# GpSimd's row transfers ahead of its weight splits, and the next rows turned ahead of the first product

**Profiler page.** How to read it: one execution, slowest core, us unless ns; L and a number is a source line. 1 busy time by engine, 2 the same in 40 slices (tenths; PEclk the granted TensorE clock), 3 DMA queues, 4 the chain that set the end, 5 groups by cost and what they waited for, 6 DMA issues and landing times.

```text
span 680.8 us, 14880 instructions
## 1 busy us (share of the span) xinstructions
PE 605.3 (89%) x4126; PEld 492.3 (72%) x4127; DVE 439.8 (65%) x1014; ACT 185.1 (27%) x241; POOL 404.3 (59%) x274
## 2 busy tenths in 40 slices
PE   3888874799999999999999469999999999999593
PEld 3676653688888888888888347888888888888482
DVE  3877857559879999978999564544543454543331
ACT  2687742022231222224314300022024200233220
POOL 1136413393798449798986811663576771669961
PEclk9999995899999999999999659999999999999797
DMA  9899970488466235566564511432434541246610
GB/s 209 221 288 295 245 227 31 157 310 276 155 223 231 77 134 181 168 217 213 208 220 153 159 33 32 155 123 85 168 127 154 190 146 63 104 155 214 229 47 39
DMA packets 81997, 113.33 MB, mean 166 GB/s; under 512 B 30553, under 2 KB 48985, under 8 KB 81840
## 3 DMA queue, kind: packets, MB, share of 16 engines
q1 hardware_dynamic: 67616, 86.00, 40.3%
q0 software_dynamic: 7840, 24.64, 10.4%
q10 hardware_dynamic: 6512, 2.30, 1.3%
HBM read 94.05 MB, written 20.08 MB: 168 GB/s over the span
## 4 chain that ended last, share of the span: by engine, by line
PE 75%; DVE 8%; issue 5%; DMA 4%; ACT 3%; POOL 2%; POOLq 1%; ACTq 1%; DVEq 0%; SPq 0%
PE b L1151 20%; PE b L1153 20%; PE b L1152 20%; PE b L1173 5%; PE b L1146 2%; PE b L1075 2%; PE b L1053 2%; POOL wl L460 2%; DMA out<-y,sidx 1%; DMA ring<-in_moe_w 1%; PE b L1063 1%; DVE kT L731 1%; DVE xrow L742 1%; DMA cap_i<-in_capacity 1%; ACT wh L662 1%
## 5 line engine op out<-in xcount | busy, mean ns | idle before, releaser
L460 POOL TENSOR_TENSOR wl<-ring,wh (+1 forms) x128 | 302.7, 2395 | 31.1 <-ACT wh L662 26.4
L662 ACT CAST wh<-ring 128x1024 f32 (+1 forms) x112 | 113.2, 1048 | 394.7 <-PE b L1153 301.2
L1151 PE MATMUL b<-wh,xTh 128*128 x320 | 131.5, 411 | 5.6 <-DVE xTl L894 3.8
L1151 PE MATMUL b<-wh,hTh 128*128 x320 | 130.7, 409 | 1.2 <-DVE hTl L909 1.2
L1153 PE MATMUL b<-wl,xTh 128*128 x320 | 127.8, 399 | 0.0
L1152 PE MATMUL b<-wh,xTl 128*128 x320 | 127.7, 399 | 0.0
L1153 PE MATMUL b<-wl,hTh 128*128 x320 | 127.2, 398 | 0.0
L1152 PE MATMUL b<-wh,hTl 128*128 x320 | 127.1, 397 | 0.0
L963 DVE SCALAR_TENSOR_TENSOR unread<-b,gates,wg_rows 128x512 f32<-128x512 f32 x144 | 99.3, 746 | 0.0
L879 DVE TENSOR_SCALAR h<-b 128x512 f32<-128x512 f32 x80 | 55.5, 697 | 55.7 <-PE b L1153 54.4
L918 DVE TENSOR_SCALAR sidx<-b 128x1 int32 (+1 forms) x38 | 6.2, 162 | 115.2 <-PE b L1153 60.0
(11 more groups left out here) (170 smaller groups left out, 646.8 us busy)
## 6 DMA issues: line engine op xcount, KB each, us to landing
ring<-in_moe_w SPq DMA_DIRECT2D x128, 512.0 KB, 3.3
vin<-in_v SPq DMA_DIRECT2D x72, 64.0 KB, 4.2
x<-xrow POOLq DMA_DIRECT2D x18, 256.0 KB, 5.5
out<-zeros SPq DMA_DIRECT2D x18, 256.0 KB
qin<-in_q SPq DMA_DIRECT2D x6, 512.0 KB, 6.7
kin<-in_k SPq DMA_DIRECT2D x6, 512.0 KB, 6.3
wg_rows<-in_moe_w_gate ACTq DMA_DIRECT2D x1, 2048.0 KB, 7.4
qin<-in_q SPq DMA_DIRECT2D x2, 384.0 KB, 5.6
```

What stands on the lines that cost most here:

```text
L460: nc.gpsimd.tensor_tensor(low, src, high.bitcast(F32), ALU.subtract).then_inc(wl_here, 1)
L662: nc.scalar.copy(dst, ring[:, i % RING]).then_inc(wh_here, 1)
L1151: nc.tensor.matmul(dst, high, weights(wh, *wt), start=start, stop=False)
```

**Old kernel.**

| | before |
|---|---|
| times of 3 runs | 684.64, 685.4, 685.54 us, median 685.4 |
| span of the profiled execution | 680.8 us |
| TensorE busy | 605.3 us, 89% of the span |
| GpSimd busy | 404.3 us, of which splits (L460) 302.7 us, 2.4 us each |
| VectorE / ScalarE busy | 439.8 / 185.1 us |
| TensorE busy in 145 to 350 and in 415 to 630 us | 100% of each stretch |
| TensorE's granted clock in 630 to 664 us | 0.85 of full; 1.00 in 415 to 630 us |
| matmuls of an expert product, spacing | 0.43 us from 643 to 648 us, 0.23 us after it |

**Task.**

```python
x = attention(q, k, v)                      # (2304, 512)
# mixture 0: top-1 expert, gate times a sigmoid of a second gate
for e in range(E):
    mask = e_idx == e
    h = np.maximum(x[mask] @ w1[e], 0.0)
    out[mask] = gate_w[mask, None] * eom[mask, e, None] * (h @ w2[e])
# mixture 1: top-1 expert of that output, capacity 576 tokens for an expert
h = np.maximum(np.einsum('ecd,edf->ecf', disp, w1), 0.0)
y = np.einsum('ecf,efd->ecd', h, w2)
out[i] = gate_w[i] * y[expert_idx[i], pos[i]]   # for the tokens kept
```

**Patch.** In each step GpSimd now issues the scatter and the gather first and does the whole split after them; the cut of the split in the middle (`middles`) is gone. Mixture 1 scatters tile g-2 in step g, as mixture 0 did, and its last two tiles go out from `xg` and `h` as they do in mixture 0. TensorE turns the rows of tile g+2 ahead of the first product of tile g+1, and VectorE writes the next gather's index ahead of `hidden_low`.

```diff
@@ -120,7 +120,6 @@
 
         pieces = sb("pieces", [P, NTAB])
 
-        middles = sb("middles", [P, NTAB])
         schedule = [sb(f"schedule{m}", [P, NTAB], I32) for m in range(2)]
 
         ring = sb("ring", [P, RING, PIECE])
@@ -468,9 +467,8 @@
             def due(m, g):
 
 
-                cuts = pool.value_load(at(schedule[m], g)[0:1, :], min_val=0, max_val=2 ** 24 - 1)
-                lo, middle, hi = pool.snap(cuts % 256), pool.snap(cuts // 256 % 256), pool.snap(cuts // 65536)
-                return lo, middle, hi
+                cuts = pool.value_load(at(schedule[m], g)[0:1, :], min_val=0, max_val=2 ** 16 - 1)
+                return pool.snap(cuts % 256), pool.snap(cuts // 256)
 
             def split(lo, hi):
                 with pool.If(lo < hi):
@@ -556,44 +554,36 @@
                                                  y[:, 0:width], None,
                                                  bounds_check=N - 1, oob_is_err=False).then_inc(y_out[m], 16)
 
-                def step(g, ahead=True, first=False):
-
-
-                    lo, middle, hi = due(m, g)
-                    if first:
-                        scatter(g - behind)
-                    split(lo, middle)
-                    if reached(g, behind) and not first:
-                        scatter(g - behind)
+                def step(g, ahead=True):
+
+                    lo, hi = due(m, g)
+                    if reached(g, 2):
+                        scatter(g - 2)
                     if ahead:
                         gather(g + 3)
-                    split(middle, hi)
-
-                def late_scatter(k):
-
-                    pool.wait_ge(late_rows_here, k + 1)
-                    pool.wait_ge(late_idx_here, k + 1)
+                    split(lo, hi)
+
+                def late_scatter(k, m=m, dst=dst, width=width):
+
+                    pool.wait_ge(late_rows_here, 2 * m + k + 1)
+                    pool.wait_ge(late_idx_here, 2 * m + k + 1)
                     stand_alone(pool)
-                    nc.gpsimd.indirect_dma_start(x2, bass.IndirectOffsetOnAxis(ap=late_idx[:, k:k + 1], axis=0),
-                                                 late_rows[k][:, 0:ROW], None,
-                                                 bounds_check=N - 1, oob_is_err=False).then_inc(y_out[0], 16)
-
-                behind = (2, 1)[m]
+                    nc.gpsimd.indirect_dma_start(dst, bass.IndirectOffsetOnAxis(ap=late_idx[:, k:k + 1], axis=0),
+                                                 late_rows[k][:, 0:width], None,
+                                                 bounds_check=N - 1, oob_is_err=False).then_inc(y_out[m], 16)
+
                 step(0)
-                if m == 0:
-                    step(1)
-                    step(2)
-                with pool.Fori((3, 1)[m], total - 3) as g:
+                step(1)
+                step(2)
+                with pool.Fori(3, total - 3) as g:
                     step(g)
                 step(total - 3, ahead=False)
-                step(total - 2, ahead=False, first=(m == 0))
-                step(total - 1, ahead=False, first=(m == 0))
+                step(total - 2, ahead=False)
+                step(total - 1, ahead=False)
                 if m == 0:
                     pool.wait_ge(lg2_in, 16)
-                    late_scatter(0)
-                    late_scatter(1)
-                else:
-                    scatter(total - 1)
+                late_scatter(0)
+                late_scatter(1)
 
         @block.scalar
         def _(act):
@@ -854,11 +844,7 @@
                 link(nc.vector.tensor_scalar(pieces[:, 1:MT + 1], pace[:, 0:MT], float(done), float(2 * E * PX),
                                              ALU.max, ALU.min))
                 link(nc.vector.memset(pieces[:, 0:1], float(done)))
-                link(nc.vector.scalar_tensor_tensor(out=middles[:, 0:MT], in0=pieces[:, 0:MT], scalar=float(PW),
-                                                    in1=pieces[:, 1:MT + 1], op0=ALU.add, op1=ALU.min))
-                link(nc.vector.scalar_tensor_tensor(out=middles[:, 0:MT], in0=pieces[:, 1:MT + 1], scalar=256.0,
-                                                    in1=middles[:, 0:MT], op0=ALU.mult, op1=ALU.add))
-                link(nc.vector.scalar_tensor_tensor(out=schedule[m][:, 0:MT], in0=middles[:, 0:MT], scalar=256.0,
+                link(nc.vector.scalar_tensor_tensor(out=schedule[m][:, 0:MT], in0=pieces[:, 1:MT + 1], scalar=256.0,
                                                     in1=pieces[:, 0:MT], op0=ALU.mult, op1=ALU.add))
                 link(nc.vector.tensor_scalar(padding[:, :], slot_n[:, :], 0.0, float(SKIP), ALU.is_equal, ALU.mult))
                 link(nc.vector.tensor_scalar(ps_gather, slot_n[:, :], -1.0, 0.0, ALU.add, ALU.max))
@@ -929,9 +915,12 @@
                     instruction.then_inc(late_step, 1)
                     dve.wait_ge(late_step, late_steps[0])
 
+                def late_index(k, j):
+                    nc.vector.tensor_scalar_max(late_idx[:, k:k + 1], at(ps_scatter, j), 0.0).then_inc(late_idx_here, 1)
+
                 def late_places(k, j):
 
-                    nc.vector.tensor_scalar_max(late_idx[:, k:k + 1], at(ps_scatter, j), 0.0).then_inc(late_idx_here, 1)
+                    late_index(k, j)
                     late_link(nc.vector.tensor_scalar(late_w[:, k, 0:1], at(ps_scatter, j), 1.0 / P, -63.75 / P, ALU.mult, ALU.add))
                     late_link(nc.vector.tensor_scalar(late_w[:, k, 1:2], late_w[:, k, 0:1], ROUND, -ROUND, ALU.add, ALU.add))
                     late_link(nc.vector.scalar_tensor_tensor(out=late_w[:, k, 2:3], in0=late_w[:, k, 1:2], scalar=-float(P),
@@ -940,8 +929,8 @@
                     late_link(nc.vector.tensor_scalar(late_tile[:, k, :], ps_numbers[:, 0:NT], late_w[:, k, 1:2], None, ALU.is_equal))
 
                 def late_scaled(k, j, bank):
-                    dve.wait_ge(y_done[0], j + 1)
-                    nc.vector.tensor_scalar(late_rows[k][:, 0:D], bank, at(gates[0], j), None, ALU.mult).then_inc(late_rows_here, 1)
+                    dve.wait_ge(y_done[m], j + 1)
+                    nc.vector.tensor_scalar(late_rows[k][:, 0:D], bank, at(gates[m], j), None, ALU.mult).then_inc(late_rows_here, 1)
 
                 def late_turned(k):
                     dve.wait_ge(late_T_done, k + 1)
@@ -978,10 +967,9 @@
                         return
                     last_bank = b01[:, 0:BANK]
                     if tail:
+                        late_scaled(1, g, last_bank)
                         if m == 1:
-                            scaled(g, last_bank)
                             return
-                        late_scaled(1, g, last_bank)
                         late_turned(0)
                         late_turned(1)
                         late_logits(0)
@@ -989,6 +977,8 @@
                         return
                     hidden_high(g, 0)
                     hidden_high(g, 1)
+                    if not nearly:
+                        next_rows(g + 3)
                     hidden_low(g, 0)
                     hidden_low(g, 1)
                     relu(g + 1, 0)
@@ -1005,22 +995,23 @@
                         hidden_high(g + 1, 1, tail=True)
                         hidden_low(g + 1, 1)
                         if m == 1:
-                            scaled(g)
+                            late_index(0, g)
+                            late_index(1, g + 1)
+                            scaled(g - 1)
+                            late_scaled(0, g, result_bank(dve, g))
                             return
                         late_scaled(0, g, result_bank(dve, g))
                         scaled(g - 1)
                         late_places(0, g)
                         late_places(1, g + 1)
                         return
-                    next_rows(g + 3)
                     x_split(g + 2)
-                    if m == 0 and reached(g, 1):
-                        next_logits(g - 1, range(E // 2, E))
+                    if reached(g, 1):
+                        if m == 0:
+                            next_logits(g - 1, range(E // 2, E))
                         scaled(g - 1)
-                    if m == 0 and not reached(g, 1):
+                    elif m == 0:
                         dve.wait_ge(wg2_in, 32)
-                    if m == 1:
-                        scaled(g)
 
                 expert_steps(dve, m, step)
 
@@ -1238,10 +1229,11 @@
                     following = expert_of(g + 1)
                     hidden_T(g, 0)
                     hidden_T(g, 1)
+                    if not nearly:
+                        rows_T(g + 2)
                     first_product(g + 1, 0, *following)
                     first_product(g + 1, 1, *following)
                     if not nearly:
-                        rows_T(g + 2)
                         second_product(g, *this)
                         return
                     last_one.extend(following)
```

**Estimate beforehand.** TensorE was taken to set the pace in both mixtures, busy all the time except at mixture 1's end. Starts 6.4 + clock 1.5 - end 3.3 = +4.6 us on 685.4 gave 690.0 us, range 684.5 to 694.0 us.

**After the run.** The edit cost 1.5% of the run time.

The changed kernel takes 695.28 us (median of 4 runs, 693.76 to 696.12) against 685.47 us for the kernel before on the same chip: ratio 1.0152, 95% interval 1.0126 to 1.0179, so 9.8 us slower. A second group of runs gave 1.0157 (1.0126 to 1.0187). The profiled execution has a span of 694.4 us, 13.6 us more than that of before; 3.1 us of this lie ahead of step 0 of mixture 0, in attention and routing, where the change only takes two small VectorE operations out; that step began anywhere from 129.3 to 133.5 us in the profiles of this study.

A forecast was written before the change was run, and what follows sets the result against it.

The forecast's parts named there:

- the two starts: Start of each mixture: rows of tile 2 wait for xg to come free; 3.2 us lost in each, 6.4 us together.
- a clock term: After the idle stretch at each mixture's start: lower clock, 0 to 2.5 us more each time, 1.5 us in the sum.
- the end: End of mixture 1: most of the 6.6 us gather wait goes, w1 splits end later; 3.3 us gained in the sum.
- the middle of mixture 0: Between start and end of mixture 0: TensorE busy all the time, no slack to give back lost time; no term.
- The strongest way to the other side: Start waits shrink to 1.5 us each, mixture 1's end gains 10 us: 678.5 us; chance of over 0.2% faster 0.13.

**Why the prediction was wrong.**

The forecast was 690.0 us, 4.6 us slower, with a range to 694.0; measured were 695.3 us, 9.8 us slower. The direction was right, the size was not.

**Where it failed.** The sum was made of the two starts, a clock term and the end. It said that within both mixtures TensorE is busy all the time, and took the middle of mixture 0 as untouched but for a shift. That held for the order before. The change does two things there at once: it wants the rows of tile g+2 5.6 us earlier in the step, and it no longer puts a transfer between the two groups of four in a step with eight splits. Such steps come with an expert of one tile, twice in mixture 0. There GpSimd is 19 us in its splits. The first time, in the profile after, the next gather is issued only at 213.13 us though its index was there at 203.02, and TensorE, which wants the rows at about 214.7 us, gets them at 217.46. The two steps of TensorE that want such rows (6 and 16 of mixture 0) took 17.0 and 16.4 us instead of 12.5, 8.3 us more in the first profile (7.0 in a second one), with 4.8 us of wait in them. The forecast put nothing on them; this was its main error, and it is shown: with the second four splits put off by a step, and nothing else altered in the changed kernel, both steps took 12.5 us and the kernel 689.3 us (1.0086 of the kernel before instead of 1.015). That is 4.5 us less, give or take 2.3, and the forecast was 5.2 us short. The sign was in the profile before: eight splits in a row had delayed a gather at the end of mixture 1 by so much that TensorE waited 6.6 us. The forecast followed that case and never asked where else the new order would put eight splits in a row.

**The starts.** The forecast had the third gather waiting for the one buffer `xg` in both mixtures, and 3.2 us lost in each. The cause is right: with that gather in a buffer of its own, or with the rows of step 0 turned late, step 0 took 13.6 to 13.8 us again and the kernel 686.5 and 685.3 us (1.0023 and 1.003). The loss of a start without any clock loss is 2.3 us and not 3.2 (a new wait of 3.2 us in place of one of 0.9 us), since the rows came 3.3 us after the issue (134.47 to 137.77) and not 4.1 us. With the clock the two starts took 6.1 us more than before in one profile and 4.6 in another, and turning the rows of step 0 late took 8.4 us off the timed median; the forecast had 6.4 + 1.5 = 7.9 us for both.

**The clock.** The forecast put 1.5 us on the two starts together and no new loss elsewhere. In the first profile after it is 1.6 us at the first start and none at the second, so that term held; but there are 1.8 us more in each of steps 6 and 16 of mixture 0, and 2.3 us at the end, below. The granted clock stands in the eighth column of these stretches (bounds, length, then the busy time of TensorE, its weight loads, VectorE, ScalarE and GpSimd, clock, DMA share, GB/s). First the changed kernel, after the wait of 2.7 us in step 6 of mixture 0; then the kernel whose step 0 turns its rows late, after 2.4 us in the same step:

```profile
217.00:221.00 4.00, 3.54 (x11) 2.96 (x12) 3.11 (x6) 0.05 (x1) 2.12 (x3) 0.58 0.17 67
```

```profile
209.00:213.00 4.00, 3.73 (x18) 3.14 (x19) 2.99 (x7) 0.00 (x0) 2.46 (x3) 1.00 0.17 67
```

The first 4 us hold 11 matmul instructions, the second, at full speed throughout, 18. And three profiles of the very same wait of 3.2 us, in step 0 of mixture 0: the second profile of the changed kernel, the first one, and the kernel with the eight splits broken up.

```profile
136.00:140.00 4.00, 4.00 (x20) 3.27 (x19) 2.05 (x4) 0.00 (x0) 2.63 (x2) 1.00 0.22 57
```

```profile
138.00:142.00 4.00, 4.00 (x14) 3.17 (x13) 1.35 (x3) 0.00 (x0) 2.50 (x2) 0.64 0.15 40
```

```profile
136.00:140.00 4.00, 4.00 (x13) 3.23 (x12) 1.35 (x3) 0.00 (x0) 2.19 (x2) 0.50 0.09 25
```

The step took 16.1, 17.7 and 18.7 us. The same step took 13.8 us before the change, so one wait of 3.2 us costs 2.3, 3.9 or 4.9 us: the clock may double its price or not. The Trainium skill (TensorE: Matmul & The Clock Gate, "HAM oscillation — how this bites in real kernels") says that a TensorE which waits for a transfer between bursts drops to the lower clock and starts the next burst cold; the traces agree where the clock is 0.50 to 0.64 here, and not where it stayed at 1.00 after the same wait. The same page ("What's actually happening") says that the number of matmuls which a kernel runs at the lower clock before it is at full speed varies from run to run; in the two profiles of the changed kernel above the same stretch stood at 1.00 in one and at 0.64 in the other.

**The end.** The forecast had a gain of 3.3 us here; it was 1.8 us. The path was as forecast. The wait for rows of 6.6 us shrank to 1.8 us, and TensorE then waited 5.2 us for the low parts of the last expert's w1. The forecast put their end at 647 to 648 us on the old time axis; it came at 662.7 us with all of TensorE 15.4 us later, that is 647.3 us. On that axis the first product of the last tile began at 647.7 us, 3.8 us earlier than before (651.56). What the forecast left out is the clock behind the new wait of 5.2 us, though it had counted it behind the old one:

```profile
662.00:666.00 4.00, 2.90 (x7) 2.33 (x8) 0.00 (x0) 1.71 (x2) 3.83 (x3) 0.50 0.85 296
```

The first 12 matmuls of that product stood at about 0.43 us from one to the next, and the time from it to the next hidden rows was 11.6 us, not 9.3. So 3.8 us were gained ahead of the product, 2.3 lost in it, and 0.3 gained at the tail. With the starts mended mixture 1 is 2.4 to 3.0 us shorter; the kernel before with only mixture 1's later scatter has a mixture 1 that is 1.7 us shorter, mostly through fewer matmuls at the lower clock, and was 1.5 us faster in the timed medians (683.86 against 685.38 us).

**The sum.** From the profile before and the first one after: 3.9 + 4.5 + 3.8 us (steps 0, 6 and 16 of mixture 0) + 2.2 us (step 0 of mixture 1) - 1.8 us (end) = 12.6 us. The other steps are 0.03 us shorter each, 0.8 us in all, and the stretch between the mixtures was 1.3 us shorter. This leaves 10.5 us, beside 9.8 us in the timed medians. The stretch between the mixtures came out at 44.9 to 46.4 us among the kernels tried, also where their code there is the same (46.2 us with step 0 turned late, 44.9 us with the buffer of its own), so its 1.3 us are not put down to the change. What makes it differ stays open, as does what moves the end of the attention.

The strongest way to the other side, that the end gains its full 10 us, didn't come: the splits were not in time, and the wait for rows of 6.6 us became one of 1.8 us for rows and one of 5.2 us for weights.

**What to carry to other kernels.**

Where one queue issues transfers and does long work, look for the longest run of that work in any step, not the mean one: a gather waits for all of it, and eight splits of 2.4 us outlast a step of 12.5 us. Before an operation is moved ahead on the engine that sets the pace, ask for every step, the peeled first ones too, when its input can be there; two moves that need one another (1.058 with only GpSimd's new order, 1.044 with only the early rows, 1.015 together) must be costed together. With the first step of each mixture left in its old order and the eight splits broken up, the same change is worth 0.55% (0.9945, 0.9927 to 0.9964).

**What the hardware showed that was not expected.**

The price of a short wait of TensorE isn't fixed. The same 3.2 us in the same step left the granted clock at 1.00 in one profile, at 0.64 in another and at 0.50 in a third kernel's, and the step 2.3, 3.9 or 4.9 us longer. In step 6 of mixture 0 the clock stayed at 1.00 after 2.4 us of wait, fell to 0.58 after 2.74 us, and in the kernel whose third gather has its own buffer it stayed at 1.00 after a wait as long (2.75 us), as it did in the second profile of the changed kernel (2.75 us). The stretch in the kernel with the own buffer:

```profile
215.00:219.00 4.00, 4.00 (x19) 3.21 (x18) 2.95 (x6) 0.00 (x0) 3.67 (x3) 1.00 0.43 132
```

Mending the starts alone gave 8.4 us where the step times of the second profile would give 4.6 us (16.1 + 16.1 - 2 x 13.8) and those of the first 6.1 us; so timed runs, not one profile, must say what a removed wait is worth.
